# Reciprocals of two chunks in SBUF, a new bank order and new group order on TensorE, and reordered first and last passes in a fused taps-MLP-MLP kernel

## Chip, cores and metric

One core of one Trainium2 chip runs the whole kernel in one launch. The metric is the time of one launch on the device, in microseconds (us).

## What is computed

8192 tokens of width 192 (two sequences of 4096) go through three stages, all in fp32.

```python
w = softmax of weight_gen over its 7 taps        # per token and head, 8 heads of 24
x = sum over the 7 taps of w * (the token itself and the 6 before it)
h = x @ w_in1;  x = (h - tanh(h)) @ w_out1       # MLP 1, hidden width 2048
h = x @ w_in2                                    # MLP 2, hidden width 2048
g = (a0 + a1 h + a2 h^2 + a3 h^3) / (1 + |b0||h| + |b1| h^2 + 1e-6)
out = g @ w_out2
```

## The kernel before

**Blocks, chunks, stages.** The tokens are cut into 16 blocks of 512. The hidden width is cut into 16 chunks of 128, and a block's 16 chunks into two halves of 8. Pass n works on MLP 1 of block n and, one block behind, on MLP 2 of block n-1. Passes 0 and 1 and the last four (14 to 17) are written out, passes 2 to 13 are a loop on every engine. Pass 16 has only MLP 2 of block 15, pass 17 only what is left of it. In each half of a pass there is a **short stage** (the first loop over `cc`), which makes 8 hidden chunks of MLP 1, and a **long stage** (the second loop), which makes and evaluates 8 hidden chunks of MLP 2 and runs the down projections. Below, a chunk's number is its number within its half, 0 to 7.

**TensorE (PE).** Groups of matmuls: *up1 c* and *up2 c* (`up`, L396 to L400) make one hidden chunk 128x512 in one of four PSUM banks `hid[0..3]`, each as five fp32r matmuls on high and low parts. *down1 c* (L404 to L408) adds a chunk of MLP 1 to `acc1`. *down2 c* (L423, eight records) adds a chunk of MLP 2 to `acc2`. `turn` (L389, L391) transposes the mixed tokens of the next block into banks 2 and 3. down2 runs three chunks behind (`LAG2`), so down2 5, 6 and 7 of one half stand in the next short stage, one behind each of up1 0, 1 and 2. In the long stage up2 c uses banks 0 and 1 in turn and waits, from the third on, until the numerator of chunk c-2 is done (`num_ready`). The transposes stand behind up2 0 and down1 0 of the second half.

**ScalarE (ACT).** For each chunk of MLP 1: *tanh c* (L321, from the bank) and *cast c* (L299, the high part of g). For each chunk of MLP 2: three readings of the bank (L354, L357, L359), later *ln c* (L368) and *exp c* (L380) which give the reciprocal of the denominator. The reciprocal goes into PSUM, banks 2 and 3 in turn. Two activation table loads a half stand between the stages (L321 and L326). ACT also makes the high parts of the turned input (L292, L293, behind chunk 0 of the second long stage), of MLP 1's result (L330, L331, in the short stage of the first half, behind cast 1) and copies the result `acc2` out (L337).

**VectorE (DVE).** *g c* = h - tanh(h) (L571). For each chunk of MLP 2 two numerator steps (L608, L612) and, two chunks behind, *quotient c* (L542), *scaled c* (L549) and *corrected c* (L555), which combine denominator, numerator and reciprocal; each has one operand in PSUM, the reciprocal or h. quotient, scaled and corrected of chunks 6 and 7 stand in the next short stage, ahead of g 0 and of g 1. DVE also makes low parts (L485, L487, L576 to L584) and the softmax of the taps (L492 to L506).

**GpSimd (POOL).** *lo c* (L254, the low part of g, behind cast c), the denominator's sum (L269) and the 13 steps of the tap mixing of a block (L174 multiply, L162 add, L158 last), spread over the long stages. POOL works on SBUF alone.

The order on every engine is written out by hand, with semaphores. What a bank waits for:

```python
if cc < 2:
    return num_ready, blk * NC + done - 2 + cc + 1     # up1 0, 1: numerators 6, 7
return g2_ready, blk * NC + done - 2 + cc - 2 + 1      # up1 2, 3: corrected 6, 7
```

**Both ends.** In pass 0 DVE and POOL each make a whole low part of the first weight (`weight_low`, `weight_tail_low`), and DVE makes the low parts of the third weight and all mixing steps of block 1 between the two halves. In pass 16 the halves of MLP 2 stand apart as in every pass: a short stage finishes the earlier half's chunks before the long stage begins.

Of the kernel before, what the change touches and what calls it, by code (L numbers as in the profile page):

```python
# [26 lines left out]
def taps_mlp_mlp_kernel(nc, x, weight_gen, w_in1, w_out1, w_in2, w_out2, a, b, out):  # L27
# [21 lines left out]
    with ExitStack() as ctx:  # L49
# [53 lines left out]
        up_ready = [sem("up_ready1"), sem("up_ready2")]  # L103
        down1_hi_ready, down1_ready = sem("down1_hi_ready"), sem("down1_ready")
# [29 lines left out]

        def has1(blk):
            return known(blk, 0, NB)
# [4 lines left out]
        def first_half_bank_free(n, half, cc):  # L141
# [38 lines left out]
        def weight_low(eng, i, raw):  # L180
            eng.wait_ge(up_hi_ready[i], 2)
            eng.tensor_tensor(up_lo[i][:, :], raw[:, 0, :], up_hi[i][:, :].bitcast(F32),
                              ALU.subtract).then_inc(up_ready[i], 1)

        def weight_tail_low(eng, i, raw):
            eng.wait_ge(up_hi_ready[i], 1)
            eng.tensor_tensor(up_tail_lo[i][:, :], raw[:, 1, :], up_tail_hi[i][:, :].bitcast(F32),
                              ALU.subtract).then_inc(up_ready[i], 1)
# [4 lines left out]
        def _(sp):  # L193
# [27 lines left out]
            sp.wait_ge(up_ready[0], 2)  # L221
            sp.dma_start(raw_up[:, 0, :], w_in2[0:P, :]).then_inc(raw2_in, 16)
# [15 lines left out]
        def _(pool):  # L238
# [42 lines left out]
        def _(act):  # L281
# [18 lines left out]

            def taps_exp(blk):
# [10 lines left out]
            nc.scalar.copy(down1_tail[:, :, 0:D1], raw_down[:, :, P:D]).then_inc(down1_hi_ready, 1)  # L312

            def body(n):
                for half in range(2):
                    for cc in range(HALF + 1):
                        if has1(n) and cc < HALF:
# [3 lines left out]
                            nc.scalar.activation(g1[:, cc % G_SLOTS, :], hid[:, cc % 4, :],  # L321
# [5 lines left out]
                        if half == 0 and has2(n - 1):  # L327
                            if cc == 2:
                                act.wait_ge(down1_done, n * NC)
                                nc.scalar.copy(in_hi[1][:, :], acc1[:, 0, :]).then_inc(split2_hi, 1)  # L330
                                nc.scalar.copy(in_tail[1][0:D1, :], acc1[0:D1, 1, :]).then_inc(split2_hi, 1)  # L331
# [7 lines left out]
                    if isinstance(n, int) and n == 0 and half == 0:  # L339
                        taps_exp(1)  # L340
                    if isinstance(n, int) and n == 0 and half == 0:
                        weight_high(1, raw_up, raw2_in)

                    for cc in range(HALF + 1):
                        new, old = has2(n - 1) and cc < HALF, has2(n - 1) and cc >= 1
# [15 lines left out]
                        if half == 1 and cc == 0 and has1(n + 1):  # L361
                            input_high(n + 1)
                        if has1(n) and has2(n - 1) and cc == 0:
                            first_high(n, half, HALF - 1)
                        if old:
# [5 lines left out]
                            if cc <= 2:  # L371
                                if has1(n):
# [268 lines left out]
```

## Time and profile before

| | |
|---|---|
| median of 3 runs | 1412.16 us (1412.15 to 1412.18) |
| the profiled execution | 1411.61 us |
| its span in the trace | 1409.8 us |
| TensorE granted clock, mean | 0.991 of full speed |
| PE busy | 1295.0 us (92%) |
| ACT busy | 1211.6 us (86%) |
| DVE busy | 1143.7 us (81%) |
| POOL busy | 979.5 us (69%) |
| DMA moved | 31.57 MB, 22 GB/s |

The busy share of PE counts matmuls whose ends are modelled, so it is not the share of its peak. In a timeline a row gives start, duration, engine, line, operation, output and inputs, shapes and count; the idle time ahead of the row and who ended it stand in brackets. DMA is far from a limit.

### The profile page before, as it was taken

Reading aid. Unit: us, or ns where it says so; the run is one execution under the profiler, and the core shown is the slowest. Engines: PE = TensorE matmul, PEld = TensorE weight load, DVE = VectorE, ACT = ScalarE, POOL = GpSimd, SP = SyncE. Lnnn points to the kernel's source line nnn. Section 1 sums busy time; section 2 is a strip of 40 time slices with the busy share of each in tenths; the row PEclk is TensorE's granted clock in tenths of the full one; section 3 lists DMA queues with packets and bytes.
Section 4 is the critical chain, followed back from the end, with each engine's and each line's share of the span. In section 5 each row is a group of like instructions: output and inputs, shape, how many; then the busy total and the mean of one; then the engine's idle time right before and its main releaser. Section 6 shows DMA issues by size and latency. Waiting matters only on the chain.

```text
span 1409.8 us, 20285 instructions
## 1 busy us (share of the span) xinstructions
PE 1295.0 (92%) x6016; PEld 1056.4 (75%) x6016; DVE 1143.7 (81%) x1753; ACT 1211.6 (86%) x1956; POOL 979.5 (69%) x716
## 2 busy tenths in 40 slices
PE   2699999999999999999999999999999999999976
PEld 1578777777878777877777877877787877787764
DVE  7758888787897878888787888878789887788877
ACT  3468998989899898989989899998989989898877
POOL 6387687767868677687767768776786867744422
PEclk9899999999999999999999999999999999999999
DMA  6300000000000000000000000000000000000000
GB/s 177 119 6 32 1 17 27 11 31 11 31 0 11 31 11 31 11 31 0 11 31 11 31 0 18 24 11 31 11 31 0 11 31 12 1 12 0 1 12 12
DMA packets 12256, 31.57 MB, mean 22 GB/s; under 512 B 1220, under 2 KB 7490, under 8 KB 11712
## 3 DMA queue, kind: packets, MB, share of 16 engines
q1 hardware_dynamic: 11936, 31.19, 6.9%
q8 instruction: 15, 0.25, 0.1%
q14 instruction: 17, 0.14, 0.0%
q10 hardware_dynamic: 288, 0.00, 0.0%
HBM read 24.89 MB, written 6.29 MB: 22 GB/s over the span
## 4 chain that ended last, share of the span: by engine, by line
issue 35%; POOL 35%; DVE 11%; PE 10%; ACT 7%; POOLq 1%; DMA 0%; ACTq 0%; DVEq 0%; SPq 0%
POOL g_lo L254 9%; POOL prod L174 9%; POOL work L269 8%; POOL mix_sum L162 7%; PE acc L423 4%; DVE work L555 2%; DVE hid L549 2%; DVE work L542 2%; POOL mix_sum L174 2%; DVE work L612 1%; ACT g L321 1%; DVE g L571 1%; PE hid L396 1%; ACT L321 1%; PE hid L397 1%
## 5 line engine op out<-in xcount | busy, mean ns | idle before, releaser
L269 POOL TENSOR_TENSOR work<-work 128x512 f32<-128x512 f32 x256 | 331.3, 1294 | 220.4 <-ACT work L359 218.8
L254 POOL TENSOR_TENSOR g_lo<-g,g_hi 128x512 fp32r<-128x512 f32 x256 | 329.9, 1301 | 189.7 <-ACT g_hi L299 189.0
L423 PE MATMUL acc<-down,work 128*128 128x192 f32 x2048 | 390.2, 334 | 44.6 <-DVE work L555 44.4
L423 PEld LDWEIGHTS acc<-down,work 128*128 128x128 f32 x2048 | 335.1, 190 | 105.3 <-DVE work L555 97.0
L396 PE MATMUL hid<-in_hi,up_hi 128*128 128x512 f32 x512 | 242.9, 474 | 43.5 <-DVE work L612 25.8
L571 DVE TENSOR_TENSOR g<-hid,g 128x512 f32<-128x512 f32 x256 | 171.1, 687 | 122.6 <-ACT g L321 121.5
L608 DVE TENSOR_TENSOR work<-work,hid 128x512 f32<-128x512 f32 x256 | 174.6, 682 | 97.8 <-ACT work L359 97.2
L321 ACT ACTIVATE g<-hid 128x512 f32<-128x512 f32 x256 | 149.6, 596 | 82.2 <-PE hid L400 76.0
L354 ACT ACTIVATE work<-hid,neg 128x512 f32<-128x512 f32 x256 | 197.0, 770 | 18.9 <-PE hid L400 18.5
L398 PE MATMUL hid<-in_hi,up_lo 128*128 128x512 f32 x512 | 204.5, 399 | 0.0
L397 PE MATMUL hid<-in_lo,up_hi 128*128 128x512 f32 x512 | 204.3, 399 | 0.0
L400 PE MATMUL hid<-in_tail,up_tail_lo 128*128 128x512 f32 x512 | 203.7, 398 | 0.0
L399 PE MATMUL hid<-in_tail,up_tail_hi 128*128 128x512 f32 x512 | 203.3, 397 | 0.0
L299 ACT CAST g_hi<-g 128x512 fp32r<-128x512 f32 x256 | 158.1, 618 | 45.5 <-DVE g L571 45.5
L612 DVE SCALAR_TENSOR_TENSOR work<-work,neg,hid 128x512 f32<-128x512 f32 x256 | 190.6, 745 | 5.7
L549 DVE SCALAR_TENSOR_TENSOR hid<-work,neg,hid 128x512 f32<-128x512 f32 x256 | 191.5, 748 | 0.0
L368 ACT ACTIVATE work<-work,biases 128x512 f32<-128x512 f32 x256 | 186.4, 728 | 5.1 <-POOL work L269 4.6
L555 DVE SCALAR_TENSOR_TENSOR work<-work,hid 128x512 f32<-128x512 f32 x256 | 175.2, 684 | 18.3 <-DVE hid L549 0.9
L359 ACT ACTIVATE work<-hid,root 128x512 f32<-128x512 f32 x256 | 176.1, 688 | 0.0
L357 ACT ACTIVATE work<-hid,root 128x512 f32<-128x512 f32 x256 | 173.9, 679 | 0.0
L542 DVE SCALAR_TENSOR_TENSOR work<-work,hid 128x512 f32<-128x512 f32 x256 | 173.8, 679 | 0.0
L380 ACT ACTIVATE hid<-work 128x512 f32<-128x512 f32 x256 | 154.2, 602 | 8.1
(76 smaller groups left out, 1891.6 us busy)
## 6 DMA issues: line engine op xcount, KB each, us to landing
x_rows<-in_x SPq DMA_DIRECT2D x14, 960.0 KB
out<-res SPq DMA_DIRECT2D x16, 384.0 KB, 2.3
work<-in_moe_w_in SPq DMA_DIRECT2D x2, 1024.0 KB, 11.4
work<-in_moe_w_in SPq DMA_DIRECT2D x4, 512.0 KB, 12.1
taps<-in_weight_gen SPq DMA_DIRECT2D x16, 112.0 KB, 2.0
work<-in_moe_w_out SPq DMA_DIRECT2D x1, 1536.0 KB, 18.1
down<-in_moe_w_out SPq DMA_DIRECT2D x1, 1536.0 KB, 10.1
x_rows<-in_x SPq DMA_DIRECT2D x1, 768.0 KB
```

The costliest lines, as they stand in the source:

```text
L254: nc.gpsimd.tensor_tensor(g1_lo[:, cc, :], g1[:, cc % G_SLOTS, :], g1_hi[:, cc, :].bitcast(F32), ALU.subtract).then_inc(lo1_ready, 1)
L269: nc.gpsimd.tensor_tensor(quad[:, jj % W_SLOTS, :], quad[:, jj % W_SLOTS, :], lin[:, jj % A_SLOTS, :], ALU.add).then_inc(q_ready, 1)
L396: nc.tensor.matmul(h, up_hi[i][:, f], in_hi[i][:, :], start=True, stop=False)
L397: nc.tensor.matmul(h, up_hi[i][:, f], in_lo[i][:, :], start=False, stop=False)
L398: nc.tensor.matmul(h, up_lo[i][:, f], in_hi[i][:, :], start=False, stop=False)
L399: nc.tensor.matmul(h, up_tail_hi[i][:, f], in_tail[i][:, :], start=False, stop=False)
L400: nc.tensor.matmul(h, up_tail_lo[i][:, f], in_tail[i][:, :], start=False, stop=True).then_inc(done, 1)
L423: mm = nc.tensor.matmul(acc2[:, t // 2, t % 2 * D:(t % 2 + 1) * D], acts[:, t * P:(t + 1) * P], down2[:, c, :], start=(c == 0 and t % 2 == ...
L542: nc.vector.scalar_tensor_tensor(out=q, in0=q, scalar=Q0 * Q_SCALE, in1=hid[:, 2 + c % 2, :], op0=ALU.add, op1=ALU.mult).then_inc(newton_d ...
L549: nc.vector.scalar_tensor_tensor(out=r, in0=num[:, c % S_SLOTS, :], scalar=neg[:, 0:1], in1=r, op0=ALU.add, op1=ALU.mult).then_inc(scaled_ ...
L555: nc.vector.scalar_tensor_tensor(out=num[:, c % S_SLOTS, :], in0=quad[:, c % W_SLOTS, :], scalar=-2.0, in1=hid[:, 2 + c % 2, :], op0=ALU.a ...
L612: nc.vector.scalar_tensor_tensor(out=s, in0=s, scalar=neg[:, 1:2], in1=h, op0=ALU.add, op1=ALU.mult).then_inc(num_ready, 1)
```

## The change

- The reciprocals of chunks 6 and 7 of each half go to SBUF (the chunk's own slot of `lin`), in place of banks 2 and 3; quotient, scaled and corrected of these chunks then read them there. exp 6 and exp 7 no longer wait for corrected 4 and 5.
- The short stage starts with banks 2 and 3 (up1 0 and 1 wait for corrected 4 and 5, up1 2 and 3 for numerators 6 and 7), and down2 5, 6, 7 move from behind up1 0, 1, 2 to behind up1 1, 3, 4.
- The long stage begins with the transposes (second half), then down1 0, up2 0, down1 1, up2 1, down1 2, up2 2, down1 3; ACT's and DVE's split of the turned input (`input_high`, `input_low`) moves ahead of chunk 0 and ahead of `taps_scale`.
- The copy of the result leaves ACT's short stage and stands on DVE at the end of the first short stage.
- First passes: the low parts of the first weight are split by columns between DVE and POOL, `memset` on POOL goes first, the mixing steps of block 1 are interleaved with g 3 to 7, the third weight's parts move to the end of pass 0.
- Last passes: MLP 1's result is split inside the last long stage of pass 15, pass 16 runs its 16 chunks as one pipeline without a short stage.

```diff
+        def first_bank(cc):
+
+            return hid[:, (cc + 2) % 4, :]
...
             if cc < 2:
-                return num_ready, blk * NC + done - 2 + cc + 1
-            return g2_ready, blk * NC + done - 2 + cc - 2 + 1
+                return g2_ready, blk * NC + done - 3 + cc
+            return num_ready, blk * NC + done - 3 + cc
+
+        def reciprocal_of(c):
+
+            return hid[:, 2 + c % 2, :] if c % HALF < HALF - 2 else lin[:, c % A_SLOTS, :]
...
-            weight_tail_low(nc.gpsimd, 0, raw_up)
             pool.wait_ge(mixed_ready, 1)
             pool.wait_ge(share_ready, 1)
             nc.gpsimd.memset(x_rows[:, 0:LOOK - TPB, :], 0.0).then_inc(cleared, 1)
+            weight_low(nc.gpsimd, 0, raw_up, cols=slice(F // 2, F), done=up_rest_ready)
+            weight_tail_low(nc.gpsimd, 0, raw_up, cols=slice(F // 2, F), done=up_rest_ready)
...
-                        if half == 0 and has2(n - 2) and cc == 4:
-                            act.wait_ge(down2_done, (n - 1) * NC)
-                            wait(act, stored, 16 * (n - 2))
-                            nc.scalar.copy(res[:, :].rearrange("p (i t) -> p i t", i=2),
-                                           acc2[:, :, 0:2 * D]).then_inc(res_ready, 1)
...
+                    if half == 1 and has1(n + 1):
+                        input_high(n + 1)
+                    for cc in range(HALF if last(n) and half == 0 else HALF + 1):
...
+                        if half == 1 and cc == HALF - 1 and last(n + 1):
+                            middle_high(n + 1)
...
-                            nc.scalar.activation(hid[:, 2 + (cc - 1) % 2, :], lin[:, jo, :], ACT.Exp,
+                            nc.scalar.activation(reciprocal_of(jj - 1), lin[:, jo, :], ACT.Exp,
                                                  scale=-1.0).then_inc(rec_ready, 1)
...
-                        if has2(left) and cc < LAG2:
-                            down2_chunk(left, left_c - LAG2 + cc)
+                        if has2(left) and not last(n) and cc in (1, 3, 4):
+                            down2_chunk(left, left_c - LAG2 + (1, 3, 4).index(cc))
...
+                    if half == 1 and has1(n + 1):
+                        pe.wait_ge(g1_ready, n * NC + HALF + 6)
+                        pe.wait_ge(mixed_ready, n + 2)
+                        turn(mixed)
                     for cc in range(HALF):
                         c = half * HALF + cc
+                        if has1(n) and cc < 3:
+                            mlp1_down(n, half, cc)
...
                             elif has1(n):
-                                pe.wait_ge(g1_ready, n * NC + half * HALF + 5 + cc)
+                                pe.wait_ge(g1_ready, n * NC + half * HALF + 7 + cc)
...
+                        if last(n) and half == 0 and cc < LAG2:
+                            down2_chunk(n - 2, NC - LAG2 + cc)
+                        if has2(n - 1) and (cc >= LAG2 or last(n) and half == 1):
                             down2_chunk(n - 1, c - LAG2)
...
-                r = hid[:, 2 + c % 2, :]
+                r = reciprocal_of(c)
...
+            def result(n):
+                dve.wait_ge(down2_done, (n - 1) * NC)
+                wait(dve, stored, 16 * (n - 2))
+                nc.vector.tensor_copy(res[:, :].rearrange("p (i t) -> p i t", i=2),
+                                      acc2[:, :, 0:2 * D]).then_inc(res_ready, 1)
...
+                            if cc >= 3:
+                                mix_step_of(nc.vector, 1, cc - 3)
...
+                        for j in range(HALF - 3, MIX_STEPS):
+                            mix_step_of(nc.vector, 1, j)
+                    if half == 0 and has2(n - 2) and not last(n):
+                        result(n)
+                    if half == 1 and has1(n + 1):
+                        input_low(n + 1)
                     if half == 1 and known(n, 0, NB - 2):
                         taps_scale(n + 2)
...
+                        if last(n) and half == 0 and cc == LAG2:
+                            result(n)
...
+                        if half == 1 and cc == HALF - 1 and last(n + 1):
+                            middle_low(n + 1)
+                            middle_tail_low(n + 1)
+                    if isinstance(n, int) and n == 0 and half == 1:
+                        weight_tail_low(nc.vector, 1, raw_up)
+                        weight_low(nc.vector, 1, raw_up)
```

## Rows read from the trace of the kernel before

**Rows 1.** Timeline of PE, from one second half into the next first half.
```profile
753.28 1.57 PE L423 MATMUL acc<-down,work 128*128 128x192 f32 x8 [0.64 <-DVE work L555]
...
756.41 1.57 PE L423 MATMUL acc<-down,work 128*128 128x192 f32 x8 [0.40 <-DVE work L555]
...
770.43 0.50 PE L396 MATMUL hid<-in_hi,up_hi 128*128 128x512 f32 x1 [0.75 <-DVE work L612]
```

**Rows 2.** Timeline of ACT there: exp 7, cast 1, tanh 3.
```profile
751.07 0.60 ACT L380 ACTIVATE hid<-work 128x512 f32<-128x512 f32 x1
...
757.07 0.62 ACT L299 CAST g_hi<-g 128x512 fp32r<-128x512 f32 x1 [0.34 <-DVE g L571]
...
759.18 0.60 ACT L321 ACTIVATE g<-hid 128x512 f32<-128x512 f32 x1 [0.54 <-PE hid L400]
```

**Rows 3.** Timeline of DVE there: quotient 6, g 0, corrected 7, g 1, first numerator.
```profile
751.08 0.68 DVE L542 SCALAR_TENSOR_TENSOR work<-work,hid 128x512 f32<-128x512 f32 x1
...
753.62 0.69 DVE L571 TENSOR_TENSOR g<-hid,g 128x512 f32<-128x512 f32 x1 [0.39 <-ACT g L321]
...
755.67 0.69 DVE L555 SCALAR_TENSOR_TENSOR work<-work,hid 128x512 f32<-128x512 f32 x1
756.27 1.28 DVE L571 TENSOR_TENSOR g<-hid,g 128x512 f32<-128x512 f32 x2
...
768.91 0.69 DVE L608 TENSOR_TENSOR work<-work,hid 128x512 f32<-128x512 f32 x1 [3.06 <-ACT work L359]
```

**Rows 4.** Timeline of POOL there: a mixing step, then lo 0.
```profile
750.23 1.85 POOL L162 TENSOR_TENSOR mix_sum<-mix_sum,prod 128x768 f32<-128x768 f32 x1
...
755.19 1.28 POOL L254 TENSOR_TENSOR g_lo<-g,g_hi 128x512 fp32r<-128x512 f32 x1 [3.12 <-ACT g_hi L299]
```

**Rows 5.** Timelines of DVE and POOL: one instruction, at two times.
```profile
4.91 0.39 DVE L494 TENSOR_TENSOR taps<-taps,tap_stat 128x224 f32<-128x224 f32 x1
...
719.67 1.16 DVE L494 TENSOR_TENSOR taps<-taps,tap_stat 128x224 f32<-128x224 f32 x1
...
719.29 1.29 POOL L254 TENSOR_TENSOR g_lo<-g,g_hi 128x512 fp32r<-128x512 f32 x1
```

**Rows 6.** Timelines of POOL, DVE, ACT and PE, from a first into its second half.
```profile
707.92 1.54 POOL L174 TENSOR_TENSOR prod<-x_rows,taps 128x768 f32<-128x768 f32 x1
709.54 1.83 POOL L158 TENSOR_TENSOR mixed<-mix_sum,prod 128x768 f32<-128x768 f32 x1
...
708.77 0.68 DVE L542 SCALAR_TENSOR_TENSOR work<-work,hid 128x512 f32<-128x512 f32 x1
...
713.95 1.28 DVE L571 TENSOR_TENSOR g<-hid,g 128x512 f32<-128x512 f32 x2
...
723.39 1.28 ACT L326 ACT_TABLE_LOAD   x1
...
726.50 0.59 ACT L292 CAST in_hi<-hid 128x512 fp32r<-128x512 f32 x1
...
728.03 0.68 DVE L485 TENSOR_TENSOR in_lo<-hid,in_hi 128x512 fp32r<-128x512 f32 x1
...
731.45 0.50 PE L396 MATMUL hid<-in_hi,up_hi 128*128 128x512 f32 x1 [0.68 <-DVE work L612]
```

**Rows 7.** Timelines of PE and DVE in pass 0.
```profile
29.17 0.80 PE L396 MATMUL hid<-in_hi,up_hi 128*128 128x512 f32 x1 [4.49 <-POOL up_tail_lo L187]
...
67.26 0.79 PE L396 MATMUL hid<-in_hi,up_hi 128*128 128x512 f32 x1 [12.66 <-DVE g L571]
...
65.64 0.96 DVE L158 TENSOR_TENSOR mixed<-mix_sum,prod 128x768 f32<-128x768 f32 x1
```

**Rows 8.** Timelines of PE and ACT in pass 16: up2 0, chunk 7, chunk 8.
```profile
1340.67 0.53 PE L396 MATMUL hid<-in_hi,up_hi 128*128 128x512 f32 x1
...
1362.64 0.76 ACT L354 ACTIVATE work<-hid,neg 128x512 f32<-128x512 f32 x1
...
1374.18 0.78 ACT L354 ACTIVATE work<-hid,neg 128x512 f32<-128x512 f32 x1 [6.89 <-PE hid L400]
```

More of the change, by code:

```diff
@@ L133, in known, with last @@
             return not isinstance(n, int) or low <= n < high
+        def last(n):
+            return isinstance(n, int) and n == NB
         def has1(blk):
@@ L139, in has2, with first_bank_free @@
             return known(blk, 0, NB)
-        def first_half_bank_free(n, half, cc):
+        def first_bank(cc):
+            return hid[:, (cc + 2) % 4, :]
+        def first_bank_free(n, half, cc):
             blk, done = (n - 2, NC) if half == 0 else (n - 1, HALF)
@@ L299, in first_high, with middle_high @@
                 nc.scalar.copy(g1_hi[:, cc, :], g1[:, cc % G_SLOTS, :]).then_inc(hi1_ready, 1)
+            def middle_high(n):
+                act.wait_ge(down1_done, n * NC)
+                nc.scalar.copy(in_hi[1][:, :], acc1[:, 0, :]).then_inc(split2_hi, 1)
+                nc.scalar.copy(in_tail[1][0:D1, :], acc1[0:D1, 1, :]).then_inc(split2_hi, 1)
             def taps_exp(blk):
@@ L312, in _ @@
             nc.scalar.copy(down1_tail[:, :, 0:D1], raw_down[:, :, P:D]).then_inc(down1_hi_ready, 1)
+            taps_exp(1)
             def body(n):
@@ L326, in body @@
                             nc.scalar.preload_act_table_set("natural_log_exp_and_others")
[L327 to L331, printed above, removed]
+                        if half == 0 and has2(n - 1) and not last(n) and cc == 2:
+                            middle_high(n)
                         if half == 1 and known(n, 0, NB - 2) and cc == 6:
                             taps_exp(n + 2)
-                        if half == 0 and has2(n - 2) and cc == 4:
-                            act.wait_ge(down2_done, (n - 1) * NC)
-                            wait(act, stored, 16 * (n - 2))
-                            nc.scalar.copy(res[:, :].rearrange("p (i t) -> p i t", i=2),
-                                           acc2[:, :, 0:2 * D]).then_inc(res_ready, 1)
[L339 to L345, printed above, removed]
+                    if half == 1 and has1(n + 1):
+                        input_high(n + 1)
+                    for cc in range(HALF if last(n) and half == 0 else HALF + 1):
+                        new, old = has2(n - 1) and cc < HALF, has2(n - 1) and (cc >= 1 or last(n) and half == 1)
                         jj = half * HALF + cc
@@ L442, in body @@
                             if cc < 4:
-                                s, count = first_half_bank_free(n, half, cc)
+                                s, count = first_bank_free(n, half, cc)
                                 wait(pe, s, count)
@@ L541, in quotient @@
                 q = quad[:, c % W_SLOTS, :]
-                nc.vector.scalar_tensor_tensor(out=q, in0=q, scalar=Q0 * Q_SCALE, in1=hid[:, 2 + c % 2, :], op0=ALU.add,
+                nc.vector.scalar_tensor_tensor(out=q, in0=q, scalar=Q0 * Q_SCALE, in1=reciprocal_of(c), op0=ALU.add,
                                                op1=ALU.mult).then_inc(newton_done, 1)
@@ L563, in body @@
                     for cc in range(HALF):
-                        if has2(left) and cc < 2:
+                        if has2(left) and cc < 2 and not (last(n) and half == 1):
                             quotient(left, left_c - 2 + cc)
@@ L570, in body @@
                             dve.wait_ge(tanh_ready, i + 1)
[L571 removed]
+                            nc.vector.tensor_tensor(g1[:, cc % G_SLOTS, :], first_bank(cc), g1[:, cc % G_SLOTS, :],
                                                     ALU.subtract).then_inc(g1_ready, 1)
[L573 removed]
+                        if half == 0 and has2(n - 1) and not last(n):
                             if cc == 3:
[L575 to L587 removed]
+                                middle_low(n)
+                            if cc == 4:
+                                middle_tail_low(n)
+                        if isinstance(n, int) and n == 0 and half == 0:
+                            if cc == 1:
+                                taps_scale(1)
+                            if cc == 2:
+                                down_tail_low()
+                            if cc >= 3:
+                                mix_step_of(nc.vector, 1, cc - 3)
                         if half == 1 and known(n, 0, NB - 2) and cc == 4:
@@ L598, in body @@
                         c = half * HALF + cc
+                        if last(n) and half == 0 and cc == LAG2:
+                            result(n)
                         if has2(n - 1):
                             j = (n - 1) * NC + c
-                            if cc >= 2:
+                            running = cc >= 2 or last(n) and half == 1
+                            if running:
                                 quotient(n - 1, c - 2)
                                 scaled(n - 1, c - 2)
-                            if cc in (2, HALF - 2, HALF - 1):
+                            first = cc in (2, HALF - 2, HALF - 1) and not last(n)
+                            if running and first:
                                 corrected(n - 1, c - 2)
@@ L608, in body @@
                             nc.vector.tensor_tensor(s, s, h, ALU.mult).then_inc(s2_done, 1)
-                            if 2 < cc < HALF - 2:
+                            if running and not first:
                                 corrected(n - 1, c - 2)
```

88 lines of the change are left out of this document (38 added, 50 removed).

## The prediction

> **What bounds the kernel now.** I read the page first: PE is busiest, but ACT and DVE are not far behind, so the question is which wait ends last in a stage. The timeline of PE answers it for one half [rows 1]: PE idles three times, 0.64 us and 0.40 us ahead of down2 6 and down2 7 (both for `corrected` on DVE) and 0.75 us ahead of up2 2 (for the first numerator). That is 1.79 us a half. The reader should then see that these waits have two different roots. The first two belong to the order: down2 6 and 7 stand where their inputs are not yet made. The third is the end of a chain through the short stage: tanh, g and cast of the last chunks, a table load, the readings of chunk 0, its numerator, then up2 2. So I next read the chain on ACT, DVE and POOL at both stage changes, into the first half [rows 2 to 4] and into the second [rows 6]. In the short stage ACT's tanh 3 waits 0.54 us for PE [rows 2]; that is how the first two waits reach the chain.
>
> **Order on PE and banks.** Removing the two waits lets PE reach the end of the short stage 0.64 + 0.40 = 1.04 us earlier in each half. If all three waits went, a block would gain 3.6 us, and 14 blocks 50 us; that is the far bound. But the third wait is set by the chain, and there the gain is what tanh 3 gains: 0.5 us into the first half [rows 2]; I take 0.6 into the second, where PE holds ACT in the same way but the third wait is followed by more work. down1 groups ahead of up2 cost nothing: PE has as many groups as before, and they fill time ahead of up2 2. Without anything else a block gains 1.1 us.
>
> **Reciprocals in SBUF.** This is the edit that I expect to decide. quotient, scaled and corrected of chunks 6 and 7 now read two tensors in SBUF, in a stretch where POOL works. What that can cost, DVE shows with a tensor_tensor of two SBUF inputs [rows 5]: 0.39 us when POOL is idle, 1.16 us when a POOL instruction is under way. The latter began 0.38 us before and ended 0.91 us after the start of the DVE one, which then needed 0.25 us more. So DVE waits until POOL's instruction is over, and only 0.14 us of its own time lies under the wait. The six instructions are scalar_tensor_tensor; no row shows that form with two SBUF inputs, so its cost is bounded by nothing and by this row, and I take the row, as the operands are alike.
>
> By the Trainium skill, "SBUF — State Buffer", section "Who interferes with whom", a DVE instruction with two SBUF inputs contends with a GpSimd instruction that reads SBUF, whatever the operation, and whoever comes first holds the shared port for its whole instruction. By that rule all twelve instructions of a block are exposed and the change ends slower; without it the time would be that of the rival without a conflict below. No run here shows it for this form yet.
>
> *Into the first half.* quotient 6 would start at 751.08 [rows 3], but POOL's add runs to 752.08 [rows 4]: it ends 1.00 - 0.14 = 0.86 us late, of which the 0.39 us of idle time ahead of g 0 [rows 3] takes up a part: g 0 is 0.4 late. lo 0 (755.19, 1.28 us [rows 4]) and corrected 7 (755.67 [rows 3]) both hang on g 0 and keep their distance: corrected 7 meets lo 0 with 0.80 us to go, lo 0 itself is held 0.24 by scaled 7, and 0.14 lies under the wait: 0.9 late. g 1 is 1.3 late. cast 1 waits for g 1 already (0.34 idle [rows 2]), so tanh 3 comes 1.3 - 0.54 = 0.8 us later than now; following the overlaps I take **+0.7 us**.
>
> *Into the second half.* quotient 6 (708.77) meets a multiply that runs to 709.46, and ends at 710.0. The last mixing step (L158) has been waiting since 709.54 [rows 6], takes its turn for 1.7 us, and scaled 6 ends at 712.3, 2.2 us late. After the idle time ahead of g 0 (as in [rows 3]) 1.7 remain, corrected 7 adds 0.9: g 1 comes at 716.6 in place of 713.95 [rows 6]. From there ACT runs five tanh-cast pairs at its own pace (0.60 and 0.62 [rows 2], overlapping, 1.0 a pair) where PE paced it before, so the table load comes at about 723.5 instead of 723.39 [rows 6], or 0.8 later if the taps' subtraction meets a lo as in [rows 5]. Then the two input copies (0.59 each [rows 6]) lead chunk 0 instead of following it, and on DVE the two splits (0.68 each [rows 6]) and the four scaling steps of the taps lead the first numerator; the last of these four has two SBUF inputs and starts within 0.1 us of POOL's sum of chunk 0. With both races won the fourth up2 (731.45 [rows 6]) comes 0.6 late, with one lost 1.8, with both 3.0. I take **+1.7 us**.
>
> Sum for a block 2.4 us. Passes 2 to 14 have both changes of stage in full: 13 x 2.4 = +31 us; what passes 1 and 15 add and give about cancels. The bounds are 13 x 1.3 = 17 and 13 x 3.7 = 48 with the conflict, and 14 x -1.1 = -15 without it.
>
> **Small edits.** Exp into SBUF: 0.60 us into PSUM against 0.62 for a cast from SBUF to SBUF [rows 2], 0.02 x 4 a block, at most 1 us in all, taken as nothing. By the Trainium skill, "VectorE: DVE Perf Modes", section on the TRN2 errata, ScalarE's fixed part is 224 cycles between SBUF operands against 172 from PSUM, 43 ns; an estimate from that would be 2.6 us in all. Result copy on DVE: 0.96 us by DVE's row of the same width [rows 7]; it lies in the 3.06 us idle ahead of the first numerator [rows 3], and without that cover would cost 14 us. Taking it from ACT gives between nothing and its length; I take nothing, as ACT's casts 4 and 5 wait for DVE there, which has two splits between g 3 and g 4.
>
> **First passes.** PE waits 4.49 us for POOL's weight part [rows 7]; with the part split, DVE's half of the tail must let POOL's first half pass, so I take 1 us. The wait of 12.66 us [rows 7] is DVE's: two weight parts and thirteen mixing steps that end at 66.6. Interleaved, five steps each wait for a lo (1.29 [rows 5]): the steps end near 57, ten us earlier. Behind that, the weight parts moved to the end of pass 0 meet POOL's mixing for block 2 and give about 1 back. I take **-9 us**; -14 if nothing collides, -5 if more is given back.
>
> **Last passes.** up2 0 of pass 16 (1340.67 [rows 8]) now stands behind the split alone and not behind six DVE instructions of chunks 6 and 7 (about 0.68 each [rows 3]): -4.1. Between chunk 7 and chunk 8 ACT idles 6.89 us [rows 8], which the single pipeline removes. Against it, the result copy (0.96) now lies in a stretch where DVE has no idle time, and corrected 6 meets a POOL sum: +2. I take **-9 us**, -6 to -11.
>
> **Sum.** 1411.6 (the profiled execution, 0.5 under the median) + 31 - 9 - 9 = 1424.6, on the scale of the median **1425 us**, 0.9% slower. About 0.2% is what a measurement can tell from no change here.
>
> **Rivals and chances.**
> - *The conflict costs what I count* (speaks for it: rows 5; against: another form of instruction): 1425, own range 1415 to 1441. 0.44, and 0.08 more for both races always lost: 1411.6 + 48 - 18 = 1441. Slower 0.52.
> - *Cheapest conflict*: both races won, 1411.6 + 17 - 18 = 1411, same: 0.08.
> - *The conflict is there but falls into idle time*: if g 1 is late by no more than tanh 3's 0.54 us and the second half's slack, a block neither gains nor loses: 1411.6 + 0 - 18 = 1394. For it: PE paces ACT into the second half. It decides when the two conflicts together cost under 1.3 us a block. Faster, 0.20.
> - *No conflict* (scalar_tensor_tensor doesn't wait for POOL): 1411.6 - 15 - 14 - 11 = 1372. Faster, 0.20.
> - That the order does nothing (the third wait keeps its place) is in all four: the gain through tanh 3 is small in each.
>
> Faster 0.40, same 0.08, slower 0.52. The range is 1370 to 1438: it reaches the rival without conflict and leaves out the half of it below and the worst case above.
>
> **What would show it.** On PE, no idle time ahead of down2 6 into the first half, and up2 2 still waiting for L612. On DVE, L542, L549 and L555 with long instances, over 1.2 us, at each change of stage, and g 1 1.3 and 2.6 us later against quotient 6. On POOL, lo 0 stretched. If these lines keep their 0.68 to 0.75 us throughout, the conflict is refuted and the time lies below 1400. The first long wait on PE in pass 0 should shrink to 1 to 3 us, the gap of 11.5 us between chunks 7 and 8 of pass 16 to ACT's pace of a chunk. I am wrong if the ends give over 30 us, or if the blocks in the loop run faster than before.

## The result, and the profile after

The kernel after the change takes 1430.2 us (median of 4 runs, 1429.28 to 1432.49), the kernel before 1412.16: a ratio of 1.0132, 95% interval 1.0115 to 1.0150. It is 1.3% slower; 1425 us and "slower" had been the likeliest case. The profiled execution took 1430.45 us with a span of 1428.7.

Where the 18.9 us of span come from is read from the transposes (`turn`), which come once for each of the 16 blocks. Here are the first transposes of turns 3 and 16 on the timeline of PE, first of before, then of after.

```profile
138.17 0.62 PE L389 MATMUL hid<-ident,mixed 128*128 128x128 f32 x4
...
1225.56 0.60 PE L389 MATMUL hid<-ident,mixed 128*128 128x128 f32 x4
```

```profile
128.33 0.60 PE L399 MATMUL hid<-ident,mixed 128*128 128x128 f32 x4
...
1249.48 0.60 PE L399 MATMUL hid<-ident,mixed 128*128 128x128 f32 x4
```

Up to turn 3 after is 9.8 us ahead. The 13 blocks between take 1121.2 us in place of 1087.4 (86.24 a block in place of 83.65): +33.8. Behind turn 16 after takes 1428.7 - 1249.5 = 179.2 us, before 184.2: -5.0. The prediction had -9, +31 and -9. "Pitch" below is always this time from turn 3 to turn 16, divided by 13.

The change into a first half on PE, which answers to [rows 1]:

```profile
770.95 1.57 PE L433 MATMUL acc<-down,work 128*128 128x192 f32 x8 [0.47 <-DVE work L574]
777.20 0.50 PE L414 MATMUL acc<-g_hi,down_hi 128*128 128x512 f32 x1 [1.19 <-DVE in_tail L593]
784.33 0.50 PE L406 MATMUL hid<-in_hi,up_hi 128*128 128x512 f32 x1 [0.87 <-DVE work L652]
```

The wait ahead of down2 6 is gone, the one ahead of down2 7 is still there, the one for the first numerator too, and a new one of 1.19 us stands ahead of down1 0. Into the second half both waits for `corrected` are still there (0.55 and 0.81 us from 286 to 300 us). From 300 to 1200 us PE waits 18.2 us for `corrected`, where it waited 21.3 before: the conflict hides nearly all that the new place of down2 was to gain. On DVE and POOL at that place, for [rows 3, 4]:

```profile
764.18 1.69 DVE L561 SCALAR_TENSOR_TENSOR work<-work 128x512 f32<-128x512 f32 x1
765.79 0.74 DVE L568 SCALAR_TENSOR_TENSOR work<-work,neg 128x512 f32<-128x512 f32 x1
766.64 0.69 DVE L574 SCALAR_TENSOR_TENSOR work<-work 128x512 f32<-128x512 f32 x1
767.25 0.68 DVE L608 TENSOR_TENSOR g<-hid,g 128x512 f32<-128x512 f32 x1
...
769.30 1.60 DVE L574 SCALAR_TENSOR_TENSOR work<-work 128x512 f32<-128x512 f32 x1
770.82 1.27 DVE L608 TENSOR_TENSOR g<-hid,g 128x512 f32<-128x512 f32 x2
```

```profile
763.48 1.84 POOL L175 TENSOR_TENSOR mix_sum<-mix_sum,prod 128x768 f32<-128x768 f32 x1
768.82 1.53 POOL L269 TENSOR_TENSOR g_lo<-g,g_hi 128x512 fp32r<-128x512 f32 x1 [3.50 <-ACT g_hi L314]
```

quotient 6 (L561) started 0.70 us behind a mixing step that ran to 765.32; it ended 0.55 us after that, so 1.01 of its 1.69 us are waiting. corrected 7 (L574) started 0.48 us behind lo 0 and took 1.60. Of the same six instructions into the second half, the three that are held, with g 1 and the first numerator behind them, for [rows 6]:

```profile
719.00 1.24 DVE L561 SCALAR_TENSOR_TENSOR work<-work 128x512 f32<-128x512 f32 x1
720.17 2.33 DVE L568 SCALAR_TENSOR_TENSOR work<-work,neg 128x512 f32<-128x512 f32 x1
...
725.27 1.59 DVE L574 SCALAR_TENSOR_TENSOR work<-work 128x512 f32<-128x512 f32 x1
726.78 1.27 DVE L608 TENSOR_TENSOR g<-hid,g 128x512 f32<-128x512 f32 x2
...
737.98 1.43 DVE L522 TENSOR_TENSOR taps<-taps,tap_stat 128x224 f32<-128x224 f32 x1
739.33 0.68 DVE L648 TENSOR_TENSOR work<-work,hid 128x512 f32<-128x512 f32 x1
```

```profile
718.16 1.54 POOL L187 TENSOR_TENSOR prod<-x_rows,taps 128x768 f32<-128x768 f32 x1
719.78 2.17 POOL L171 TENSOR_TENSOR mixed<-mix_sum,prod 128x768 f32<-128x768 f32 x1
...
737.88 1.28 POOL L284 TENSOR_TENSOR work<-work 128x512 f32<-128x512 f32 x1 [1.92 <-ACT work L370]
```

Two mixing steps in a row hold quotient 6 and scaled 6 (L568), and the last scaling step of the taps (L522) starts 0.10 us behind POOL's sum and takes 1.43. From 300 to 1200 us the groups by line and form show the same three lines with a bank among their operands (x126) and without one (x42); columns: busy us, mean ns.

```profile
L568 DVE SCALAR_TENSOR_TENSOR hid<-work,neg,hid 128x512 f32<-128x512 f32 x126 | 94.2, 748 | 0.0
L574 DVE SCALAR_TENSOR_TENSOR work<-work,hid 128x512 f32<-128x512 f32 x126 | 86.2, 684 | 7.0
L561 DVE SCALAR_TENSOR_TENSOR work<-work,hid 128x512 f32<-128x512 f32 x126 | 85.5, 679 | 0.0
L574 DVE SCALAR_TENSOR_TENSOR work<-work 128x512 f32<-128x512 f32 x42 | 48.0, 1142 | 4.5
L568 DVE SCALAR_TENSOR_TENSOR work<-work,neg 128x512 f32<-128x512 f32 x42 | 47.1, 1121 | 0.0
L561 DVE SCALAR_TENSOR_TENSOR work<-work 128x512 f32<-128x512 f32 x42 | 45.3, 1079 | 0.0
```

The operands in SBUF cost 400 + 373 + 458 ns a chunk on average, four chunks a block: 4.9 us. ACT feels it at once: in the same stretch its casts wait 86.6 us for g, where they waited 22.4 before.

One thing in the trace was not in any case of the prediction. Of the 13 blocks, nine take 85.77 us and four 87.3. In those four the granted clock falls behind the idle time of PE ahead of up2 2; the windows of one of them (columns: us, PE busy with its count, granted clock):

```profile
380.00:396.00 16.00, 13.28 (x63) 1.00 0.12 48
398.00:400.00 2.00, 2.00 (x6) 0.50 0.00 0
402.00:410.00 8.00, 8.00 (x41) 1.00 0.00 0
```

0.50 is 1.2 GHz, the lower of the clock's two levels. PE had idled 2.12 us before, but in the nine other blocks it idled as long ahead of the same group and the clock stayed at 1.00.

### The profile page after: what moved, and what is told of

Read it like the earlier page. It is cut to its first block, busy times and chain, and to the rows that moved or that the text cites. A ratio compares the mean times of both kernels' runs of the same rounds, so it can differ in the third digit from the quotient of the medians.

```text
span 1428.7 us, 20237 instructions
## 1 busy us (share of the span) xinstructions
PE 1295.3 (91%) x6016; PEld 1062.9 (74%) x6016; DVE 1227.9 (86%) x1770; ACT 1195.8 (84%) x1940; POOL 1001.0 (70%) x717
## 4 chain that ended last, share of the span: by engine, by line
DVE 46%; issue 21%; ACT 14%; PE 14%; POOL 1%; DMA 1%; DVEq 1%; ACTq 0%; SPq 0%; POOLq 0%
DVE work L561 9%; DVE work L652 6%; DVE g L608 6%; DVE hid L568 5%; DVE work L574 5%; DVE work L648 5%; DVE work L568 4%; PE acc L433 3%; ACT work L368 2%; ACT g_hi L314 2%; ACT work L370 2%; ACT g L342 2%; ACT L347 2%; PE hid L406 2%; PE hid L407 1%
## 5 line engine op out<-in xcount | busy, mean ns | idle before, releaser
L269 POOL TENSOR_TENSOR g_lo<-g,g_hi 128x512 fp32r<-128x512 f32 x256 | 342.9, 1359 | 181.4 <-ACT g_hi L314 179.5
L433 PE MATMUL acc<-down,work 128*128 128x192 f32 x2048 | 385.0, 331 | 36.5 <-DVE work L574 33.5
L433 PEld LDWEIGHTS acc<-down,work 128*128 128x128 f32 x2048 | 340.1, 190 | 84.7 <-DVE work L574 66.1
L406 PE MATMUL hid<-in_hi,up_hi 128*128 128x512 f32 x512 | 245.8, 480 | 50.5 <-DVE work L652 40.0
L406 PEld LDWEIGHTS hid<-in_hi,up_hi 128*128 128x128 f32 x512 | 97.9, 191 | 87.4 <-DVE work L652 56.0
L568 DVE SCALAR_TENSOR_TENSOR hid<-work,neg,hid 128x512 f32<-128x512 f32 x192 | 143.6, 748 | 0.0
L574 DVE SCALAR_TENSOR_TENSOR work<-work,hid 128x512 f32<-128x512 f32 x192 | 131.2, 683 | 10.0
L187 POOL TENSOR_TENSOR prod<-x_rows,taps 128x768 f32<-128x768 f32 (+1 forms) x90 | 138.3, 1537 | 0.0
```

The costliest lines, as they stand in the source:

```text
L269: nc.gpsimd.tensor_tensor(g1_lo[:, cc, :], g1[:, cc % G_SLOTS, :], g1_hi[:, cc, :].bitcast(F32), ALU.subtract).then_inc(lo1_ready, 1)
L406: nc.tensor.matmul(h, up_hi[i][:, f], in_hi[i][:, :], start=True, stop=False)
L433: mm = nc.tensor.matmul(acc2[:, t // 2, t % 2 * D:(t % 2 + 1) * D], acts[:, t * P:(t + 1) * P], down2[:, c, :], start=(c == 0 and t % 2 == ...
L568: nc.vector.scalar_tensor_tensor(out=r, in0=num[:, c % S_SLOTS, :], scalar=neg[:, 0:1], in1=r, op0=ALU.add, op1=ALU.mult).then_inc(scaled_ ...
```

## The experiments

Ten kernels were run, in four groups, each group beside the kernel before on the same chip: 1 to 4 (before: 1412.72 us), 5, 8 and 9 (1412.11), 6 and 7 (1412.13), and 10 (1413.23).

**1. The ends alone.** The kernel before, with the change's pass 0, pass 1 and pass 16 (weights in two parts, the interleaved mixing, the single pipeline at the end). It was made from the kernel after; bank order, reciprocals, group order, split order and result copy of the loop were put back:

```diff
-            return hid[:, (cc + 2) % 4, :]
+            return hid[:, cc % 4, :]
-            return hid[:, 2 + c % 2, :] if c % HALF < HALF - 2 else lin[:, c % A_SLOTS, :]
+            return hid[:, 2 + c % 2, :]
...
```

> The kernel before with only the change's first and last passes: the loop keeps its bank order, its reciprocals in the banks, its group order and the result copy on ACT. Theory (the ends gain what the trace of after shows, 9.9 us up to the third turn and about 5 behind the last, and the loss is all in the loop): 1393 to 1398 us. Rival (the ends gain nothing by themselves, the gain seen at turn 3 belongs to the new group order): 1408 to 1412.

Measured: 1397.1 us, ratio 0.9890 (0.9873 to 0.9906), inside the theory's interval. The pitch is 83.69 us, as before; turn 3 begins at 130.5 (7.6 us earlier) and 176.3 us lie behind turn 16 (7.9 less). So the ends gain 15.6 us and the loop alone loses what is left: 1430.2 - 1397.1 = 33 us.

**2. The operands alone.** The kernel before, only with the last two reciprocals of a half in SBUF, for quotient, scaled and corrected too:

```diff
+        def reciprocal_of(c):
+            return hid[:, 2 + c % 2, :] if c % HALF < HALF - 2 else lin[:, c % A_SLOTS, :]
-                            nc.scalar.activation(hid[:, 2 + (cc - 1) % 2, :], lin[:, jo, :], ACT.Exp,
+                            nc.scalar.activation(reciprocal_of(jj - 1), lin[:, jo, :], ACT.Exp,
...
```

> The kernel before with only the reciprocals of chunks 6 and 7 of a half written to SBUF; every order stays. Theory (quotient, scaled and corrected wait for POOL's instruction): late by 1.3 us into the first half and 2.6 into the second, and here PE already waits for corrected 6 and 7, so most of it reaches PE: 1412 + 14 x 2 to 14 x 4, 1440 to 1468 us. Rival (the operands cost nothing, the new group order is at fault): 1408 to 1416 us.

Measured: 1471.7 us, ratio 1.0421 (1.0404 to 1.0439), just above the theory's interval; the pitch is 87.84 us, 4.2 more than before. The operands are the cause, and without the new order nothing softens them. In nine of the 13 blocks the granted clock falls to 0.50 as well, at an idle time of 2.75 us ahead of down2; these blocks take 88.0 us, the four others 87.5. Without the falls, 0.35 us a block on average, the time would be about 1467 us, inside the interval. PE's waits from 300 to 1200 us (total, times, longest), of before and then, for `corrected` alone, of this kernel:

```profile
PE acc L423 <- DVE work L555: 21.3, 42, 0.6
PE hid L396 <- DVE work L612: 15.7, 22, 0.8
```

```profile
PE acc L426 <- DVE work L558: 54.9, 33, 2.8
```

**3. The colliding POOL instructions taken away.** The kernel after, with five POOL instructions of a pass cut to a few columns, where the rest is not computed:

```diff
+            cut = eng is nc.gpsimd and tokens == slice(0, TPB) and j in (MIX_FIRST - 1, MIX_STEPS - 2, MIX_STEPS - 1)
...
+            if cut:
+                own, total, product = slice(0, G), mix_sum[:, 0:G], prod[:, k % 2, 0:G]
...
+                cols = slice(0, G if cc == 0 and not isinstance(n, int) else TB)
-                nc.gpsimd.tensor_tensor(g1_lo[:, cc, :], g1[:, cc % G_SLOTS, :],
+                nc.gpsimd.tensor_tensor(g1_lo[:, cc, cols], g1[:, cc % G_SLOTS, cols],
```

> The kernel after, with the POOL instructions that meet the six DVE instructions cut to a few columns: the last mixing step and the two ahead of the changes of stage, and in the loop lo 0 of each half; so this part of the mixing and of the split is not computed. Theory (conflict): the 33.8 us that the blocks lost come back and the new order may gain up to 15 more: 1381 to 1397 us. Rival (the new order itself costs): 1415 to 1430 us, with quotient and scaled short but PE waiting elsewhere.

Measured: 1392.1 us (1382.98 to 1395.32), ratio 0.9862 (0.9839 to 0.9885), inside the theory's interval. The traced run is the one of 1382.98 us; its mean granted clock is 0.994, that of the three others 0.988 to 0.991. Where POOL is cut, the three lines lose nothing (two instances of L582, in the pass behind the loop where lo 0 is whole, take about 1.58 us):

```profile
L576 DVE SCALAR_TENSOR_TENSOR work<-work,neg 128x512 f32<-128x512 f32 x44 | 32.8, 745 | 0.0
L582 DVE SCALAR_TENSOR_TENSOR work<-work 128x512 f32<-128x512 f32 x44 | 32.2, 733 | 4.7
L569 DVE SCALAR_TENSOR_TENSOR work<-work 128x512 f32<-128x512 f32 x44 | 30.0, 682 | 0.0
```

Eight of the 13 blocks take 82.25 to 82.65 us, 1.0 to 1.4 under before, and three have a fall of the clock (83.8 to 84.3). The eight show the gain of the new order with the conflict out of the way, with the reserve that POOL has less work here.

**4. The taps' scaling first.** The kernel after, with one step moved on DVE:

```diff
+                    if half == 1 and known(n, 0, NB - 2):
+                        taps_scale(n + 2)
                     if half == 1 and has1(n + 1):
                         input_low(n + 1)
-                    if half == 1 and known(n, 0, NB - 2):
-                        taps_scale(n + 2)
```

> The kernel after, with the four scaling steps of the taps ahead of the two splits of the mixed rows on DVE, where it idles 1.7 us. Theory (the last scaling step, 1.43 us, lost a race with POOL's first sum, and that delay reaches the first numerator): 1.0 to 1.5 us a block, 13 blocks, 1411 to 1418 us. Rival (up2 2 waits for POOL's sum or ACT's readings, not for DVE there): 1427 to 1432 us.

Measured: 1405.4 us, ratio to before 0.9950 (0.9934 to 0.9967): 24.8 us gained where 12 to 19 were expected, and faster than before. On DVE the four steps now fill idle time, the last takes 1.04 us, and the first numerator waits for ACT alone:

```profile
722.33 1.04 DVE L522 TENSOR_TENSOR taps<-taps,tap_stat 128x224 f32<-128x224 f32 x1
723.30 0.68 DVE L501 TENSOR_TENSOR in_lo<-hid,in_hi 128x512 fp32r<-128x512 f32 x1
723.99 0.68 DVE L503 TENSOR_TENSOR in_tail<-hid,in_tail 64x512 fp32r<-64x512 f32 x1
724.99 0.69 DVE L648 TENSOR_TENSOR work<-work,hid 128x512 f32<-128x512 f32 x1 [0.32 <-ACT work L370]
```

PE's idle time ahead of up2 2 shrinks from 2.1 to 0.9 us at most, and no block has a fall of the clock: every one takes 84.3 us. 85.77 to 84.32 is the wait (1.45 a block, the upper end of what was expected), and 86.24 - 85.77 = 0.47 a block is the clock, which the expectation had left out; 1.92 x 13 = 25 us.

**5. POOL's mixing steps moved.** The kernel after, nothing left out; no mixing step stands behind the sum of chunk 7 any more, and one has gone behind lo 3:

```diff
-                    if half == 1 and known(n, 1, NB - 1):
-                        mix_step_of(nc.gpsimd, n + 1, MIX_STEPS - 1)
...
+                        if half == 0 and known(n, 1, NB - 1) and cc == 3:
+                            mix_step_of(nc.gpsimd, n + 1, MIX_FIRST)
...
-                        if half == 0 and known(n, 1, NB - 1) and cc >= 1:
-                            mix_step_of(nc.gpsimd, n + 1, MIX_FIRST + cc - 1)
-                        if half == 1 and known(n, 0, NB - 2) and cc >= HALF - MIX_FIRST:
-                            mix_step_of(nc.gpsimd, n + 2, cc - (HALF - MIX_FIRST))
+                        if half == 0 and known(n, 1, NB - 1) and 1 <= cc < HALF - 1:
+                            mix_step_of(nc.gpsimd, n + 1, MIX_FIRST + cc)
+                        if half == 1 and known(n, 0, NB - 2) and 1 <= cc < HALF - 1:
+                            mix_step_of(nc.gpsimd, n + 2, cc - 1)
...
-MIX_FIRST = 5
+MIX_FIRST = 6
```

> The kernel after, with POOL's mixing steps moved so that none stands behind the sum of chunk 7: six steps behind the sums of chunks 1 to 6 in either half of the long stages, one behind lo 3 of the first half; nothing is left out, and corrected 7 still meets lo 0. Theory (each of the collisions costs by itself: in after's trace quotient and scaled of chunk 6 lose 3.1 of the 5.0 us that a block's twelve instructions lose): two thirds of what the conflict cost in the loop comes back, 3.7 x 2/3 x 13 = 32 us: 1392 to 1408 us. Rival (the mixing steps then meet other DVE instructions or hold up POOL's sums, so the loss only moves): 1420 to 1435 us.

Measured: 1417.2 us, ratio 1.0039 (1.0024 to 1.0053): neither interval has it. quotient and scaled are back at 683 and 746 ns, corrected still takes 1139, as it should; but the pitch falls only to 85.14. The timeline and the windows of PE show why, here in one block:

```profile
733.60 0.79 PE L406 MATMUL hid<-in_hi,up_hi 128*128 128x512 f32 x1 [2.12 <-DVE work L652]
734.18 0.63 PE L407 MATMUL hid<-in_lo,up_hi 128*128 128x512 f32 x1
...
737.12 0.39 PE L417 MATMUL acc<-g_lo,down_hi 128*128 128x512 f32 x1
```

```profile
724.00:733.00 9.00, 7.48 (x37) 1.00 0.00 0
734.00:736.00 2.00, 2.00 (x6) 0.50 0.00 0
738.00:740.00 2.00, 2.00 (x10) 1.00 0.00 0
```

Behind the same 2.1 us of idle time the clock now falls in 11 of the 12 blocks between 200 and 1240 us: some seven matmuls start 0.43 us apart in place of 0.23, 1.6 us a block (85.27 us with the fall, 83.69 in the one block without). So the moved steps do give back most of the 2.5 us a block that the theory had counted, 85.77 - 83.69 = 2.1 us between blocks without a fall, and the falls, in twelve of the 13 blocks here and in four of after, take half of it away.

**6. That reading tried.** As 5, and the taps' scaling first as in 4:

> As the run with POOL's steps moved (1417 us), with the taps' scaling ahead of the two splits, and nothing else. In that run the granted clock fell to 0.50 behind PE's idle 2.1 us ahead of up2 2 in 11 of 12 blocks, at about 1.6 us a block. Theory (that idle time is what the clock answers to; with the taps first it shrinks to under 1 us and the clock stays at 1.00): 1.6 from the clock and 1.3 from the wait, 13 blocks: 1375 to 1385 us. Rival (the clock falls for another reason, such as the moved mixing steps): the wait alone, 1397 to 1403 us, and 0.50 still in the granted clock.

Measured: 1379.6 us, ratio 0.9770 (0.9753 to 0.9786), as the theory had it: the pitch is 82.31 us and the clock stays at 1.00 in every block of the loop. The moved steps didn't make it fall.

**7. The six DVE instructions in one go.** The kernel after, where quotient, scaled and corrected of both chunks stand ahead of g 0, so that lo 0, which hangs on g 0, can't meet them:

```diff
-                        if has2(left) and cc < 2 and not (last(n) and half == 1):
-                            quotient(left, left_c - 2 + cc)
-                            scaled(left, left_c - 2 + cc)
-                            corrected(left, left_c - 2 + cc)
+                        if has2(left) and cc == 0 and not (last(n) and half == 1):
+                            quotient(left, left_c - 2)
+                            scaled(left, left_c - 2)
+                            quotient(left, left_c - 1)
+                            corrected(left, left_c - 2)
+                            scaled(left, left_c - 1)
+                            corrected(left, left_c - 1)
```

> The kernel after, with the six DVE instructions of chunks 6 and 7 in one go ahead of g 0, and nothing else changed: lo 0 can't start beside corrected 7, POOL's mixing steps still meet quotient and scaled 6. Theory (the collision of corrected 7 with lo 0 lies right on the way to g 1 and cast 1, so it reaches the pitch in full, 0.9 us each half): 1.8 us a block and 0 to 0.5 of granted clock, 1400 to 1410 us. Rival (the mixing steps catch the instructions of chunk 7 instead): 1420 to 1432 us.

Measured: 1418.4 us, ratio 1.0039 (1.0024 to 1.0053): between the two. corrected is back at 686 ns, the mixing steps don't catch chunk 7, but of the 1.8 us of DVE time that this frees in a block only 0.85 reach the pitch (85.39). The clock falls in five blocks here, behind 1.8 us of idle time; between blocks without a fall it is 0.97 (85.77 to 84.80). PE has a new wait, up1 for g 0, which now comes later: 10.3 us in 21 times from 300 to 1200 us, about 1.0 a block. It is about as long as what is missing; that it is the cause was not tried. The rival in the expectation of kernel 9 names this wait.

**8 and 9. All of it together.** POOL's steps moved and the six in one go; in the other kernel the taps' scaling first as well:

> As the run with POOL's steps moved and the six DVE instructions ahead of g 0, but with the splits still ahead of the taps' scaling. Theory: a pitch near the one without the colliding POOL work (82.4 us): 1378 to 1392 us, above the run with the taps' scaling first by 10 to 24 us. Rival (without the conflict there is time for either order): within 4 us of that run.

> As the run with POOL's steps moved, and on DVE the six instructions of chunks 6 and 7 in one go ahead of g 0 (so lo 0 can't start beside corrected 7), and the taps' scaling ahead of the two splits. Nothing is left out. Theory: no collision at a change of stage is left and the taps' race is won: the loop runs a pitch of 81 to 82.5 us in place of 86.15: 1360 to 1383 us, under both kernels. Rival (g 0 comes some 2 us later and holds up ACT's cast 0 and PE's up1 4, so the pitch stays over 84): 1400 to 1415 us.

Measured: 1372.9 us (0.9723, 0.9707 to 0.9740) with a pitch of 81.95, and with the taps first 1354.4 us (0.9590, 0.9574 to 0.9606), pitch 80.51: 4.1% faster than the kernel before and 76 us faster than the one after. Both lie under their intervals (1378 to 1392 and 1360 to 1383); the first is 18.5 us above the second, as the theory had it. Of PE's waits from 300 to 1200 us two lines are left:

```profile
PE hid L406 <- DVE work L655: 12.5, 22, 0.9
PE acc L414 <- DVE in_tail L593: 2.1, 10, 0.2
```

From after down to this kernel the pitch goes 86.24, 84.32 (taps first), 82.31 (POOL's steps moved), 80.51 (six in one go). Each step is worth about 2 us in this order; made alone, as in 5 and 7, the last two were worth 1.1 and 0.85, or 2.1 and 0.97 between blocks in which the clock doesn't fall.

**10. The last step parted.** As 6, with lo 0 of each half cut to a few columns in the loop (the edit of 3; the rest of lo 0 is not computed), and DVE's order as in the kernel after:

> As the run with POOL's steps moved and the taps' scaling first (1379.6 us, pitch 82.31), with lo 0 of each half cut to a few columns in the loop, so that corrected 7 meets nothing; the rest of lo 0 is not computed, and the DVE order stays that of the kernel after. It parts the last 1.8 us a block of the fastest kernel (1354.4 us, pitch 80.51). Theory (all of it is the collision of corrected 7 with lo 0, 0.46 us a chunk-pair on average and 0.9 in each half): a pitch of 80.3 to 80.8, with 12 blocks cut, 1355 to 1361 us. Rival (the six instructions in one go gain by themselves, since g 0's idle time falls away): 1365 to 1378 us.

Measured: 1365.9 us, ratio 0.9669 (0.9642 to 0.9695), the pitch 81.34 us: at the near edge of the rival's interval, and not all of it is the collision. Of the 1.80 us between 82.31 and 80.51, about 1.0 belongs to the collision of corrected 7 with lo 0 and about 0.8 to the six instructions in one go, with the reserve that POOL has less work here, one of the 13 blocks is not cut, and the runs lie between 1363.4 and 1370.7 us.

## Why the prediction came out

**Reciprocals in SBUF (the edit expected to decide): right, mechanism and size.** scalar_tensor_tensor without a bank waits for POOL just as the tensor_tensor of [rows 5] does. The four collisions were put at 0.86 and 0.9 into the first half, 2.2 and 0.9 into the second, 4.9 in all; the groups by line give 4.9 a block. g 1 was to come 1.3 and 2.6 us later against quotient 6; it comes 6.64 us behind it into the first half (5.19 before) and 7.78 into the second (5.18 before), 1.45 and 2.60 later. Experiment 2 shows that the operands do it, experiment 3 that POOL is the other party. By the Trainium skill, "SBUF — State Buffer", section "Who interferes with whom", any DVE instruction with two SBUF inputs is exposed to a GpSimd instruction that reads SBUF; the trace agrees for scalar_tensor_tensor (1079 to 1142 ns on average, 682 to 745 with POOL's instructions cut short).

**What of it reaches the path: right.** Into the first half +0.7 was taken: quotient 6 to up2 2 was 19.35 us before [rows 1, 3] and is 20.15 (764.18 to 784.33), +0.8. Into the second +1.7: quotient 6 to the fourth up2 was 22.68 us [rows 6]; in a block without a fall of the clock these stand at

```profile
288.60 1.25 DVE L561 SCALAR_TENSOR_TENSOR work<-work 128x512 f32<-128x512 f32 x1
```

```profile
312.89 0.39 PE L406 MATMUL hid<-in_hi,up_hi 128*128 128x512 f32 x1
```

which is 24.29, +1.6. One race of the taps was lost (L522) and one won, as in the middle one of the three cases that had been priced. These blocks take 85.77 - 83.65 = 2.1 us more, where 2.4 had been predicted: the two stretches give the 2.4, and the one between them, from the fourth up2 to the next quotient 6, is 0.28 us shorter (19.63 to 19.35), for which the sum had no term.

**What was missing: the granted clock.** The four falls add 6.2 us, which the sum had no term for; the price of a lost race is not only its own length but what PE's longer idle time may bring. +27.6 from the waits and +6.2 from the clock make the +33.8. The +31 lies between the two by luck: it was 3.4 too high for the waits and left out the clock.

**A wait not named.** down1 0 waits 1.19 us for L593, since it overwrites the accumulator that DVE's last split reads, and g 1's delay pushes that split back. It lies on the way that +0.8 already counts; in the fastest kernel, without collisions, it is at most 0.2 us.

**Order on PE and banks: right in sign, too small for a better version.** Without the conflict a block was to gain 1.1 us; experiment 3 gives 1.0 to 1.4. The fastest kernel, without collisions at the changes of stage, gives 3.1 (about 0.8 of it from DVE's new order). That is near the far bound of 3.6, but not by all three waits going: from 300 to 1200 us PE's waits for `corrected` are gone (21.3 us before), while 12.5 of 15.7 us ahead of up2 2 are left. No kernel was run that has the new order and still has its reciprocals in the banks.

**Small edits: nothing, nearly right.** Exp into SBUF takes 631 ns in place of 602, 0.12 us a block. The 43 ns that the prediction names beside this belong to a source in PSUM; here the source lies in SBUF both times and only the target has moved, so that estimate did not fit the case. The result copy (L581, 0.95 us) lies ahead of 2.2 us of idle time of DVE in the loop and costs only in the last pass, below.

```profile
L388 ACT ACTIVATE hid<-work 128x512 f32<-128x512 f32 x126 | 75.9, 602 | 4.0
...
L388 ACT ACTIVATE work<-work 128x512 f32<-128x512 f32 x42 | 26.5, 631 | 1.3
```

**First passes: -9, measured -9.8** (-7.6 with before's loop). PE's two long waits of pass 0 [rows 7], 4.49 and 12.66 us, are 3.73 and 1.89 us in after. The second gave the gain; the first was to shrink to 1 to 3 us and hardly moved:

```profile
28.33 0.76 PE L406 MATMUL hid<-in_hi,up_hi 128*128 128x512 f32 x1 [3.73 <-DVE in_tail L503]
...
57.54 0.50 PE L406 MATMUL hid<-in_hi,up_hi 128*128 128x512 f32 x1 [1.89 <-DVE g L608]
```

**Last passes: -9, measured -5.0, the one term outside its bounds (-6 to -11).** With before's loop it is -7.9, so 2.9 of the 4.0 missing come with the new loop. Of these, 1.3 arise up to up2 0 of pass 16, where corrected 7 meets lo 0 twice more (1.58 us each); the sum had let that cancel against pass 1. 0.9 follow between up2 0 and down2 0, where the granted clock is 0.50 for 6.8 us in place of 3.4, and 0.7 behind it, where PE waits for two more stretched `corrected` (1.23 and 1.17 us). The gap between chunks 7 and 8 of pass 16 [rows 8] is gone as predicted (11.5 us is now ACT's 3.1 a chunk), but up2 0 waits 4.37 us for the split, and the result copy, put at 0.96, costs PE 3.01 us, as down2 0 of the last block can't start before it. Both waits stand in experiment 1 as well (4.37 and 3.00 us), so they are within its -7.9:

```profile
1361.64 0.80 PE L406 MATMUL hid<-in_hi,up_hi 128*128 128x512 f32 x1 [4.37 <-DVE in_tail L593]
...
1376.05 1.76 PE L433 MATMUL acc<-down,work 128*128 128x192 f32 x8 [3.01 <-DVE res L581]
```

**The rivals.** *No conflict* (1372) falls by the trace; the kernels that avoid the conflict by order, at 1354 and 1373, stand about where it had put the time. *The conflict falls into idle time* (1394) falls with the pitch. *Cheapest conflict* (1411, both races of the taps won) is nearest to experiment 4, where the last scaling step is hidden: 1405. *Both races lost* (1441) didn't come. What stays open: why the clock falls behind 2.1 us of idle time in four blocks and not in the nine others of the same kernel. In experiment 3 it falls in three of the blocks with 1.78 us and in none of the three with 2.12, so the length of the idle time alone does not decide it.

## What to carry to other kernels

The operands moved from a PSUM bank to SBUF freed the bank here, but put the DVE instructions that read them in competition with POOL. Before such a move, look which instructions of POOL run at that place, price each meeting at the rest of POOL's instruction, and move POOL's work first. In this kernel that order of things turned a loss of 1.3% into a gain of 4.1%. A cause removed alone can show little, since something else takes the time: in experiment 5 the granted clock took half of the gain, and in 7 a new wait, for g 0, came in. Look at what waits next, and at the granted clock, before the reading is given up.

## What the runs showed of the hardware

- DVE's scalar_tensor_tensor on two SBUF tensors takes 0.68 to 0.75 us on average where POOL's instructions beside it are cut short (x44 each in experiment 3) and up to 2.33 us when POOL's last mixing step (2.17 us) began 0.39 us before it; with a bank among its operands it holds 0.68 to 0.75 us throughout.
- POOL is held too, but less: lo 0 takes 1.53 and 1.67 us beside these instructions and 1.28 in [rows 4], the last mixing step 2.17 in place of 1.83 [rows 6].
- The granted clock fell to 0.50 for some 3 us behind an idle time of PE of 2.1 us in 4 of 13 blocks of after and in 12 of 13 of experiment 5, and behind 1.8 us in 5 of 13 of experiment 7 and in 1 of 13 of experiment 8. It fell in no block between turns 3 and 16 of before and of experiments 1, 4, 6, 9 and 10, where PE's longest idle time there is under 1.2 us. A fall cost 1.5 to 1.6 us in these kernels and 0.5 in experiment 2.
